# Maxima of two heads in one reduction, another deal of copies between engines, and another order of loads and routing steps in a fused attention and mixture-of-experts kernel

### What does this kernel compute?

```python
scores = np.where(mask, (q @ k.T) / 8, -1e9)          # 32 heads of 576 x 576, block-causal
attn = softmax(scores); x = attn @ v                   # -> x: 2304 tokens x 512
h = x @ w_in                                           # 512 x 1024
solu = h * softmax(h)
ln = (solu - mean) / sqrt(var + 1e-6) * g_ln
x = ln @ w_out                                         # 1024 x 512
logits = (x / |x|) @ (emb / |emb|).T / tau             # 8 experts
expert = argmax(logits); gate = softmax(logits)[expert]
out[tokens of e] = gate * (relu(x @ w1[e]) @ w2[e])    # w1: 8 x 512 x 1024, w2: 8 x 1024 x 512
```

### What does the change do?

In the attention, the maxima of heads A and B come from one reduction over two banks of scores (five reductions for each pair where there were nine); the scores of query tiles 3, 2 and 0 are computed in one go; tiles 2 and 0 share one masking product; the copy of unit 3 goes from ScalarE to VectorE, that of unit 5 from VectorE to ScalarE; the value tail is padded to 128 rows. In the dense layer's last tiles the routing steps of batches 0 and 1 go one by one between VectorE's eight dot products of a tile instead of after them, and the logits of tile 15 come from TensorE. Before the tables of slots, records of slots 0 to 2 are loaded, and part of the table steps comes earlier. SyncE then loads the record of slot 3, the first four weight steps of the second expert, the records of all later slots, and the other four steps. Before, all records from slot 2 on came before any of the second expert's weights.

```diff
+REGIONS = [("A3", 3, 512), ("B3", 3, 512), ("A2", 2, 384), ("B2", 2, 384), ("A0", 0, 128), ("B0", 0, 128),
            ("T4", 4, 576), ("A1", 1, 256), ("B1", 1, 256)]
 PCOLS = 3136
-BANK_READY = {"A2": NR1, "A0": NR1, "B2": NR1, "B0": NR1}
-BANK_MAX = {"A2": 4, "B2": 6}
+S_READY = {"A3": 2, "A2": 4, "A0": 4, "T4": 5, "A1": 7}
+SR = 7
+MAX_DONE = {"A3": 2, "B3": 2, "A2": 6, "A0": 6, "B2": 6, "B0": 6, "T4": 7, "A1": 9, "B1": 9}
+NORMS = ["A3", "B3", "A2", "A0", "B2", "B0", "T4", "A1", "B1"]
 
 UNITS = [[("A3", j) for j in range(4)], [("B3", j) for j in range(4)],
          [("A2", 0), ("A2", 1), ("A2", 2), ("A0", 0)], [("B2", 0), ("B2", 1), ("B2", 2), ("B0", 0)],
+TABLE = COL["orders"] + 1
+
+
+STAR_TILES, MORE_TILES, ROWED = 8, 14, 15
 AHEAD, LEAST = 2, 3
 REGION = N + 3 * P
 RECORDS = P + E * REGION
-ONEHOT, DEST, SHIFTED, GATED, STAR, LOGITS, TABLES = (5, 34, 54), (11, 43, 63), (14, 37, 57), (17, 46, 66), 22, 48, 98
+ONEHOT, DEST, SHIFTED, GATED, STAR, LOGITS, TABLES = (5, 34, 55), (11, 40, 64), (14, 43, 58), (17, 47, 67), 22, (44, 49), 100
 SPLITS = WCH // 2
-UNIT_ACT, UNIT_DVE = [0, 2, 3, 4], [1, 5, 6]
+UNIT_ACT, UNIT_DVE = [0, 2, 4, 5], [1, 3, 6]
...
@@ -432,25 +434,31 @@
             sp.wait_ge(s_rv, STAR)
             expert = sp.value_load(star_i[0:1, 0:1], min_val=0, max_val=E - 1)
             load_pairs(expert, 1, range(4))
-            store_rows(MORE_TILES, 0)
             sp.wait_ge(s_rec[0], 16 * STAR_TILES)
             load_records(0, expert * REGION + P, ld_rec[0])
+            store_rows(MORE_TILES, 0)
             store_rows(MORE_TILES + 1, 1)
+            load_pairs(expert, 1, (4,))
             store_rows(MORE_TILES + 2, 0)
-            load_pairs(expert, 1, range(4, 6))
+            load_pairs(expert, 1, range(5, SPLITS))
             sp.wait_ge(s_rec[1], 16 * (MORE_TILES - STAR_TILES))
             load_records(1, expert * REGION + 2 * P, ld_rec[1])
-            load_pairs(expert, 1, range(6, SPLITS))
             store_rows(TILES - 1, 1)
+            sp.wait_ge(s_rec[2], 16 * (TILES - MORE_TILES))
+            load_records(2, expert * REGION + 3 * P, ld_rec[2])
             sp.wait_ge(s_rv, TABLES)
-            sp.wait_ge(s_rec[2], 16 * (TILES - MORE_TILES))
-            for s in range(AHEAD, SCOLS):
-                load_records(s, entry(sp, "row0", s, 0, RECORDS - P), ld_rec[min(s, 4)])
-            with sp.Fori(1, E) as n:
-                expert = entry(sp, "expert", n, 0, E - 1)
-                n_slots = entry(sp, "n_slots", expert, 0, TILES + AHEAD)
-                with sp.If(n_slots > 0):
-                    load_pairs(expert, entry(sp, "eorder", expert, 1, E), range(SPLITS))
+            load_records(3, entry(sp, "row0", 3, 0, RECORDS - P), ld_rec[3])
+            orders = entry(sp, "orders", 0, 1, E)
+            expert = entry(sp, "expert", 1, 0, E - 1)
+            with sp.If(orders > 1):
+                load_pairs(expert, 2, range(4))
+            for s in range(4, SCOLS):
+                load_records(s, entry(sp, "row0", s, 0, RECORDS - P), ld_rec[4])
+            with sp.If(orders > 1):
+                load_pairs(expert, 2, range(4, SPLITS))
+            with sp.Fori(2, E) as n:
+                with sp.If(n < orders):
+                    load_pairs(entry(sp, "expert", n, 0, E - 1), n + 1, range(SPLITS))
             sp.wait_ge(s_z, 16)
             for u in range(2):
                 wait_reg(sp, st_x2[u], 16 * TILES // 2 + 16)
...
@@ -601,7 +610,7 @@
                 for name in names:
                     r = R[name]
                     width = REGIONS[r][2]
-                    act.wait_ge(max_done, n * NR + BANK_MAX.get(name, r + 1))
+                    act.wait_ge(max_done, n * NR + MAX_DONE[name])
                     nc.scalar.activation(prob[:, POFF[name]:POFF[name] + width], scores_of(name), ACT.Exp,
                                          bias=nmax[:, r:r + 1], accum_out=psum_[:, r:r + 1]).then_inc(exp_done, 1)
 
 
             def act_body(b, c, last):
                 i = both(b, c)
                 bank = lambda u: (NU * c + u) % 2
                 unit(i, 0, bank(0))
+                if not last:
+                    exps(i + 1, ["A3"])
                 unit(i, 2, bank(2))
                 if not last:
-                    exps(i + 1, ["A3", "B3"])
-                unit(i, 3, bank(3))
-                if not last:
-                    exps(i + 1, ["A2", "A0", "B2", "B0"])
+                    exps(i + 1, ["B3", "A2", "A0"])
+                    act.wait_ge(unit_ready, i * NU + 4)
+                    exps(i + 1, ["B2", "B0"])
                 unit(i, 4, bank(4))
+                unit(i, 5, bank(5))
                 split_hi(b, c)
                 if not last:
...
-            gate_exps(1)
+            x2T_out(15)
+            t_hi_out(16)
             act.wait_ge(st_lo, TILES)
             split_hi(0, star_set, (0,))
-            t_hi_out(16)
             chain(17, 1, lambda: split_hi(0, star_set, (1, 2)))
+            gate_exps(1)
             rows_out(16, 0)
             x2T_out(16)
             t_hi_out(17)
             act.wait_ge(xt_ready, 1)
             nc.scalar.activation(x_hi[:].rearrange("p k j -> p (k j)"), XTP0, ACT.Copy).then_inc(xt_hi, 1)
-            split_hi(0, star_set, (3, 4))
+            split_hi(0, star_set, (3, 4, 5))
             rows_out(17, 1)
 
             def xt_hi_out(s):
@@ -762,13 +774,12 @@
                 if order is not None:
                     split_hi(order, into, range(3, SPLITS))
 
-            split_hi(0, star_set, (5,))
             relu(0, 0)
             x2T_out(17)
             split_hi(0, star_set, (6,))
             ht_hi_out(0, 0)
+            split_hi(0, star_set, (7,))
             relu(0, 1)
-            split_hi(0, star_set, (7,))
             gate_exps(2)
             ht_hi_out(0, 1)
             xt_hi_out(1)
...
@@ -839,9 +852,17 @@
             def maxes(n, names):
                 for name in names:
                     r = R[name]
-                    dve.wait_ge(s_ready, n * NR + BANK_READY.get(name, r + 1))
-                    nc.vector.tensor_reduce(nmax[:, r:r + 1], scores_of(name), AX.X, ALU.max,
-                                            negate=True).then_inc(max_done, 1)
+                    dve.wait_ge(s_ready, n * SR + S_READY[name])
+                    if name == "T4":
+                        nc.vector.tensor_reduce(nmax[:, r:r + 1], scores_of(name), AX.X, ALU.max,
+                                                negate=True).then_inc(max_done, 1)
+                        continue
+                    width, apart = REGIONS[r][2], s_col["B" + name[1]] - s_col[name]
+                    at = s_col[name] % apart
+                    heads = s_flat.rearrange("p (h c) -> p h c", c=apart)
+                    from_a = s_col[name] // apart
+                    nc.vector.tensor_reduce(nmax[:, r:r + 2], heads[:, from_a:from_a + 2, at:at + width], AX.X, ALU.max,
+                                            negate=True).then_inc(max_done, 2)
 
             def inverses(n, g):
                 lo, hi = SUMS[g]
@@ -875,8 +896,8 @@
                                         ALU.subtract).then_inc(qk_lo, 1)
 
             dve.wait_ge(s_warm, 1)
-            first_group = [name for name, _, _ in REGIONS[:NR1]]
-            second_group = [name for name, _, _ in REGIONS[NR1:]]
+            first_group = ["A3", "A2", "A0"]
+            second_group = ["T4", "A1"]
             q_rest(0, 0)
             k_rest(0, 0)
             maxes(0, first_group)
@@ -894,6 +915,7 @@
                 unit(i, 1, bank(1))
                 if not last:
                     maxes(i + 1, first_group)
+                unit(i, 3, bank(3))
                 if ahead:
                     q_rest(i + 2, c % 2)
                 if not last:
@@ -902,7 +924,6 @@
                     k_rest(i + 2, c % 2)
                 if not last:
                     inverses(i + 1, 1)
-                unit(i, 5, bank(5))
                 unit(i, 6, bank(6))
                 if not last:
                     maxes(i + 1, second_group)
...
 
+            def begin(ins):
+                steps[0] += 1
+                ins.then_inc(s_rv, 1)
+
+            def settle():
+                dve.wait_ge(s_rv, steps[0])
                 dve.wait_ge(lg_ready, t - ROWED + 1)
                 step(V.tensor_copy(logits[:, t, :], LG[:, E * (t - ROWED):E * (t - ROWED) + E]))
-
-            def tables():
-
+                if t < TILES - 1:
+                    assert steps[0] == LOGITS[t - ROWED], steps
+
+            def slots_of():
+
+                settle()
                 step(V.tensor_tensor(count, last_of(2), base0, ALU.subtract))
                 step(V.tensor_tensor(size, count, least, ALU.max))
                 step(V.tensor_scalar(tmp_i[:, 0, :], size, float(P - 1), None, ALU.add))
...
@@ -1073,11 +1163,13 @@
                 step(V.tensor_tensor(end, start, n_sl, ALU.add), lag=1)
```

(170 more changed lines are left out.)

116 lines of the change are left out of this document (73 added, 43 removed).

### What did one profiled run look like?

How to read it: one execution, slowest core, us unless ns; L and a number is a source line. 1 busy time by engine, 2 the same in 40 slices (tenths; PEclk the granted TensorE clock), 3 DMA queues, 4 the chain that set the end, 5 groups by cost and what they waited for, 6 DMA issues and landing times.

```text
span 729.9 us, 14825 instructions
## 1 busy us (share of the span) xinstructions
PE 658.3 (90%) x4233; PEld 533.0 (73%) x4234; DVE 457.5 (63%) x1071; ACT 324.5 (44%) x698; POOL 222.8 (31%) x306
## 2 busy tenths in 40 slices
PE   2999999999899999999999787339999997999993
PEld 2888888887788888878787566227887875878772
DVE  5798898986359889899998935025222267363221
ACT  2677777776244444443444431034222256253120
POOL 3666667663003132212352523101111111111111
PEclk9999999999999999999999799759999999999998
DMA  5233443331201010100140221156111148340110
GB/s 159 75 105 110 126 121 103 99 87 43 116 29 59 29 57 29 57 31 29 58 160 29 73 87 29 32 173 217 43 43 43 43 160 274 121 156 29 43 44 23
DMA packets 33574, 61.01 MB, mean 84 GB/s; under 512 B 9713, under 2 KB 10865, under 8 KB 33410
## 3 DMA queue, kind: packets, MB, share of 16 engines
q1 hardware_dynamic: 29602, 50.06, 21.7%
q0 software_dynamic: 3936, 10.51, 4.4%
HBM read 47.24 MB, written 13.84 MB: 84 GB/s over the span
## 4 chain that ended last, share of the span: by engine, by line
PE 71%; DVE 11%; issue 4%; DMA 4%; SPq 4%; ACT 3%; POOL 1%; DVEq 0%; ACTq 0%; POOLq 0%
PE OE L1459 12%; PE HE L1459 11%; PE H L1356 11%; PE OUT L1366 8%; PE ring L1270 7%; PE O L1285 7%; PE S L1259 6%; DVE dot L958 4%; DMA raw<-in_w 3%; PE S L1252 2%; PE HTP L1453 2%; SPq L317 2%; PE TR L1386 2%; SPq L427 2%; ACT wx L689 1%
## 5 line engine op out<-in xcount | busy, mean ns | idle before, releaser
L1459 PE MATMUL OE<-wx,t_hi 128*128 (+1 forms) x320 | 104.6, 408 | 8.5 <-DVE t_lo L1143 6.9
L1459 PE MATMUL HE<-wx,x_hi 128*128 (+1 forms) x320 | 104.4, 408 | 1.1 <-DVE x_lo L1138 0.8
L498 POOL TENSOR_SCALAR prob<-prob,rinv 128x512 f32<-128x512 f32 (+2 forms) x144 | 84.3, 605 | 61.5 <-DVE rinv L851 61.5
L1366 PE MATMUL OUT<-wx,t_hi 128*128 128x512 f32 x288 | 93.0, 405 | 5.9 <-DVE t_lo L948 5.9
L958 DVE SCALAR_TENSOR_TENSOR dot<-x,emb_b 128x512 bf16<-128x512 f32 x128 | 94.4, 790 | 0.0
L605 ACT ACTIVATE prob<-S,nmax 128x512 f32<-128x512 f32 (+2 forms) x144 | 77.9, 561 | 33.2 <-DVE nmax L843 33.2
L1356 PE MATMUL H<-wx,x_hi 128*128 128x512 f32 x288 | 82.4, 408 | 2.2 <-DVE x_lo L918 1.9
L1124 DVE TENSOR_TENSOR wx<-raw,wx 128x1024 f32 (+1 forms) x40 | 47.9, 1222 | 48.4 <-ACT wx L689 40.3
L843 DVE TENSOR_REDUCE nmax<-S 128x1 f32<-128x512 f32 (+2 forms) x144 | 65.8, 510 | 12.8 <-PE S L1262 11.6
L1459 PEld LDWEIGHTS OE<-wx,t_hi 128*128 128x128 f32 x320 | 57.9, 191 | 20.2 <-issue 8.3
L1459 PEld LDWEIGHTS HE<-wx,x_hi 128*128 128x128 f32 x320 | 58.0, 190 | 18.3 <-issue 7.7
(11 more groups left out here) (198 smaller groups left out, 1187.2 us busy)
## 6 DMA issues: line engine op xcount, KB each, us to landing
raw<-in_w SPq DMA_DIRECT2D x40, 512.0 KB, 4.4
k_raw<-in_kT SPq DMA_DIRECT2D x16, 288.0 KB, 3.2
x_rows<-x SPq DMA_DIRECT2D x18, 256.0 KB, 2.3
vm<-in_v_main SPq DMA_DIRECT2D x16, 256.0 KB, 2.5
wraw<-in_w_moe SPq DMA_DIRECT2D x16, 256.0 KB, 3.2
x_rows_ahead<-x SPq DMA_DIRECT2D x14, 256.0 KB, 2.1
q_raw<-in_qT SPq DMA_DIRECT2D x16, 144.0 KB, 3.0
q_raw<-in_qT SPq DMA_DIRECT2D x16, 128.0 KB, 2.8
```

Of the source, the lines that this page charges most:

```text
L498: nc.gpsimd.tensor_scalar(p, p, rinv[:, r:r + 1], 1.0, ALU.mult, ALU.mult).then_inc(norm_done, 1)
L1366: last = T.matmul(OUT[:], x[:, k, :], w[:, 2 * KD + k, :], start=(k == 0 and n == 0), stop=(k == KF - 1 and n == 2))
L1459: mm = T.matmul(to, x[:, k, :], wx[:, bass.ds(par, 1), part, chunk, :].rearrange("p o n -> p (o n)"), start=(first and n == 0), stop=(last ...
```

### How fast was the old version?

| what | value |
|---|---|
| time, median of 3 | 731.27 us (728.58 to 731.49) |
| the profiled execution's own time | 731.86 us |
| its span | 729.9 us |
| busy in the span | PE 658.3, DVE 457.5, ACT 324.5, POOL 222.8 us |
| mean granted TensorE clock | 0.967 |
| attention, 30 to 200 us | PE busy 167.13 of 170, DVE 136.99, ACT 116.20, POOL 95.90 |
| dense layer, 200 to 315 us | PE busy 115.00 of 115, DVE 96.60 |
| dense to expert slots, 335 to 500 us | PE busy 126.30 of 165, granted clock 0.89 |
| expert slots, 500 to 550 us | PE busy 49.71 of 50 |
| expert slots to the end, 600 to 730 us | PE busy 113.55 of 130 |

### Faster or slower?

Change in run time: -2.9%.

The kernel with the change takes 709.48 us (median of 4 runs, 708.84 to 710.82) beside 731.38 us for the kernel before in the same session: the ratio is 0.9712, with a 95% interval of 0.9690 to 0.9735. It is 21.9 us faster, inside the forecast range of 706 to 726 us and further down than its middle, 715 us.

The account below looks back on a forecast made before the run. TensorE was taken to bound nearly all of the kernel, except the passage to the expert slots. Terms of 10 us (loads), 2 us (tables) and 4 us (tile 15, waits) summed to 16 us: 715 us predicted, range 706 to 726.

Parts of the forecast that it names:

- the routing steps: Dense layer's last tiles: short steps placed between VectorE's dot products are off the path while TensorE is full; worth nothing.
- the order of loads: Passage to the expert slots: second expert's first weights ahead of later records start slot 3 at 487 instead of 497: 10 us.
- earlier tables: After slot 0's output: about a third of the 6 us of table steps moves ahead, 2 us.
- tile 15's logits with shorter waits around the first expert's weights: Before the slots: tile 15's dots leave VectorE ahead of a 2.87 us wait, with shorter weight waits; estimated 4 us.
- The attention gains nothing: Attention: almost nothing from joined maxima and re-dealt copies; VectorE has slack, TensorE loses under 1 us of work.
- The way to the other side: Attention: tighter handovers stall TensorE 1.5 us for each of 16 pairs, 24 us, giving 739 us; slower given 0.05.

### Why was the prediction right, and where its sizes were not?

**Main cause.** The change is 21.9 us faster because TensorE stands still less between tile 12 of the dense layer and the fourth expert slot. By the two traces slot 0 starts 9.0 us earlier (413.00 instead of 422.04), slot 2 14.4 us (445.30 instead of 459.73), slot 3 24.1 us (472.94 instead of 497.00), and the span ends 22.4 us earlier. Before the change, at the starts of slots 0 and 2:

```profile
422.04 0.62 PE L1459 MATMUL HE<-wx,x_hi 128*128 128x512 f32 x2
...
459.73 0.73 PE L1459 MATMUL HE<-wx,x_hi 128*128 x2 [0.85 <-DVE x_lo L1138]
```

Each of three parts, undone alone in the changed kernel, costs about 5 to 6 us: with the second expert's weights loaded after the slot records the kernel took 715.29 us, with the routing steps behind the dot products 714.33 us, with tile 15's logits back on VectorE 714.90 us, beside 709.48 us with the whole change (the three were measured in another session, in which the kernel before took 731.03 us instead of 731.38). That is 5.8, 4.8 and 5.4 us. These three must not be added up. From tile 11's second product to slot 0 TensorE takes 86.9 us before the change and 79.4 with it (77.8 in two kernels that do not differ from it there), 85.2 with the routing steps behind the dots and 84.1 with tile 15's logits on VectorE: either one undone takes back more than half of what is gained there.

A further 5.4 us lie between the starts of slots 0 and 2 (37.7 us before, 32.3 after), and none of the three parts makes them: with one part undone the stretch takes 30.2, 32.5 and 33.8 us. Most of it is slot 0, from its start to that of slot 1: 20.7 us before, 16.4 us in the changed kernel and in all three with one part undone. The traces show what went: before, SyncE issued the last two of the first expert's eight weight steps behind its wait for the second batch's records, which took 11.0 us; ScalarE's split then waited 3.97 us for a weight step, with the high parts in order behind it, and TensorE waited 3.02 us. The change issues these steps ahead of that wait. SyncE, ScalarE and TensorE before:

```profile
425.64 0.92 SPq L422 DMA_DIRECT2D raw<-in_w  x2
```

```profile
430.06 1.06 ACT L689 ACTIVATE wx<-raw 128x1024 fp32r<-128x1024 f32 x1 [3.97 <-DMA raw<-in_w]
```

```profile
432.54 0.83 PE L1459 MATMUL OE<-wx,t_hi 128*128 128x512 f32 x2 [3.02 <-DVE t_lo L1143]
```

SyncE and TensorE after:

```profile
404.18 4.78 SPq L424 DMA_DIRECT2D raw<-in_w  x3
```

```profile
421.36 0.70 PE L1578 MATMUL OE<-wx,t_hi 128*128 128x512 f32 x2 [0.47 <-DVE t_lo L1241]
```

This is read from the traces; no run changed these loads alone.

**The sum was near in part by luck.** I had added up 10 us for the order of loads, 2 us for earlier tables, 4 us for tile 15's logits with shorter waits around the first expert's weights, and nothing for the routing steps. The order was worth about half of its term, and the routing steps, at nothing, measured 4.8 us; the two errors lie on opposite sides. The tables' 2 us came out: from slot 0's output on VectorE to the finished tables it is 6.9 us before (442.7 to 449.6) and 5.0 after (429.3 to 434.4).

**The attention gains nothing: right in the number, not in the reason.** I said that VectorE has slack there and that TensorE would lose under 1 us of work. The attention part alone gave a ratio of 1.0003 (0.9982 to 1.0024). But both engines did lose work. The stretch from 30 to 190 us, whose columns are the length, then busy time and instructions of PE, PEld, DVE, ACT and POOL, granted clock, share of the DMA engines and GB/s: first before, then with the attention part alone.

```profile
30.00:190.00 160.00, 159.04 (x1873) 132.59 (x1870) 133.25 (x319) 112.91 (x334) 94.23 (x159) 1.00 0.37 108
```

```profile
30.00:190.00 160.00, 154.92 (x1831) 130.12 (x1826) 129.77 (x261) 111.01 (x334) 93.08 (x156) 1.00 0.38 108
```

TensorE is busy 4.1 us less, VectorE 3.5 us less. A pair of heads nevertheless takes as long, 10.28 us instead of 10.24 (the mean of twelve pairs, by the starts of the scores of query tile 4: 48.14 to 171.53 us with the attention part, 49.03 to 171.93 before). The maxima by form, first before, then in the changed kernel, and from that kernel a row of TensorE's waits from 40 to 190 us (total, times, longest) and a stretch of the chain of waits, show where the 4 us went:

```profile
L843 DVE TENSOR_REDUCE nmax<-S 128x1 f32<-128x512 f32 x28 | 18.0, 686 | 0.6
```

```profile
L864 DVE TENSOR_REDUCE nmax<-S 128x2 f32<-128x1024 f32 x14 | 17.1, 1225 | 2.7 <-PE S L1372 2.5
```

```profile
PE O L1393 <- DVE probT L877: 2.8, 13, 0.3
```

```profile
115.33 0.90 PE S L1362 x12
...
116.62 0.82 DVE nmax L864
...
117.81 0.69 DVE probT L877
...
118.55 1.09 PE O L1393 x16
```

A joined maximum of two heads takes 1225 ns where one head took 686, so two cost 1372: VectorE saves 147 ns on that one. But TensorE now hands all scores of three tiles over in one go and then waits, once in each pair, until VectorE has finished the last maximum and copied unit 3. The chain, which from 100 to 121 us lay on TensorE alone before, now runs over VectorE for the length of a maximum and a copy, 0.82 and 0.69 us. What TensorE no longer does comes back as idle time, most of it this wait: 2.8 us in 13 waits. That the joined handover is what makes this wait is read from the chain; no run took it apart.

**The order of loads: right mechanism, mis-sized term.** I put the loading of the second expert's first weights ahead of the slot records at 10 us; it measured 5.8 us when undone and 5.4 us when done alone in the kernel before (ratio 0.9931, 0.9910 to 0.9952). That the wait would move from slot 2's first half to the second half of its output, and end with the last record, was right. So was the time from the tables to the last record: 30.9 us forecast, 30.8 measured. Three things were left out. From the last record's issue to slot 3's start I had put 6.5 us, and the trace has 7.8 us (465.19 to 472.94). The products after the wait start at the lower of TensorE's two clock levels, 1.2 and 2.4 GHz: the granted clock is 0.50 from 468.7 to 471.5 us, after the 12.99 us without a product, and 0.98 from 471.5 to 476; two products of the same size take 1.05 us at 470.16 and 0.62 at 472.94. Next, 1.8 us of the 10 came from elsewhere in the change: from the tables to slot 3 it is 47.4 us before (449.6 to 497.0) and 45.6 in the changed kernel with the records first again (434.4 to 480.0), for the register reads that the weights need now stand before the records; from the last record to the first weight step it was 2.8 us before (478.47 to 481.28) and is 0.7 there. And the second half of the weights now arrives while slot 3 already runs: with the records first slot 3 starts 7.1 us later than after the change, but only 5.4 us remain at the end of the span. ScalarE's timeline after the change shows this, where the relu of slot 3 stands in order behind a split whose weights had still to land:

```profile
476.54 1.06 ACT L700 ACTIVATE wx<-raw 128x1024 f32 x1 [2.39 <-DMA raw<-in_w]
478.09 0.60 ACT L752 ACTIVATE scr<-HE 128x512 f32<-128x512 f32 x1 [0.49 <-issue]
```

That the last record and not the first weights sets the start of slot 3 now is shown by a kernel in which these weights are issued 12 records later: it took 708.62 us beside 709.48, with the 12.99 us of waiting cut in two (7.56 and 5.09 us), and slot 3 started only 1.2 us later.

The last record lands 1.69 us after its issue by the chain, and 1.9 us after it VectorE goes on, for 1 KB. The Trainium skill, in "DMA: Bandwidth & Descriptors", section "Anatomy of one DMA", states a fixed cost of about 2.0 us for a DMA on GpSimd's path, whatever its size; this load, on SyncE's queue, comes near it. The next record is issued 1.1 us after the last, before that one has landed, so it is the 1.1 us of issue for each record that adds up.

**Routing steps between the dot products: the step of the prediction that failed.** The change puts the short routing steps of the batches one by one between VectorE's dot products instead of behind them. I said they are off the path while TensorE is full, and put them at nothing. With the steps behind the dots again, the changed kernel took 714.33 instead of 709.48 us. That is 4.8 us. TensorE was not full: its second product of tile 12 waited 1.06 us before the change and not at all after it.

```profile
348.41 0.73 PE L1366 MATMUL OUT<-wx,t_hi 128*128 128x512 f32 x2 [1.06 <-DVE t_lo L948]
```

The chain of waits of the kernel before, at tile 12, shows the way: VectorE's dot products (L958), its last routing step there (L1027), ScalarE's gate exponential (L683), then in order its scaled rows (L665) and the high parts (L673), then VectorE's low parts and TensorE.

```profile
339.80 5.12 DVE dot L958 x14
...
345.28 0.24 DVE rt L1027
...
345.70 0.70 ACT x L665
...
347.15 0.49 ACT t_hi L673
...
347.66 1.07 DVE t_lo L948 x2
```

ScalarE's timelines there, first of the kernel before, then after:

```profile
345.54 0.26 ACT L683 ACTIVATE rt<-rt 128x64 f32<-128x64 f32 x1 [4.46 <-DVE rt L1027]
```

```profile
341.15 0.26 ACT L694 ACTIVATE rt<-rt 128x64 f32<-128x64 f32 x1 [1.73 <-DVE rt L1082]
```

Seven of the eight dots stand in this chain and take 5.1 us. A step of 0.2 us behind them is small, but ScalarE, which needs its result, is held up by the dots before it: 4.46 us before, 1.73 after. The gain is not in VectorE's busy time but in what the other engines, in order, hang on. In the same way the best experts of the second batch came late for TensorE's counts: 2.42 us of waiting with the steps behind the dots, 0.66 between them. With the steps behind the dots tile 12's second product starts 13.4 us after tile 11's instead of 11.9, and tile 16's 16.6 us after tile 15's instead of 13.3: 4.9 us at the two places.

**Tile 15's logits: right, too small.** I put the move of these logits to TensorE, with shorter waits around the first expert's weights, at 4 us together. With the dots of tile 15 back on VectorE the kernel took 714.90 us, 5.4 more: TensorE waited 5.72 us for tile 16's rows, whose variance came behind the dots, and 0.43 us with the change. The waits around the first expert's weights come on top: they are most of the 4.2 us by which slot 0 got shorter.

**The way to the other side did not happen.** Stalls of TensorE in the attention of 1.5 us for each pair of heads were the risk that I named. The recorded waits of TensorE for the copy of unit 3 are at most 0.3 us each, about its own saving for a pair.

### What carries over to other kernels?

Where a long run of small transfers, each with an address from a register, stands in one issuing queue, work out when the last one is issued (here 24 times 1.1 us), and see what waits for all of them: putting urgent loads ahead moves the wait to that next point, and the gain is the work between the two points less what comes late behind them. A short step behind long ones on an in-order engine costs its consumer the long ones; put it where its consumer needs it, even if its own engine's busy time stays the same. And less work on the engine that bounds a loop gives nothing if the same edit gathers its handovers into one long wait for the next engine.

### What did the runs show of the hardware that I had not expected?

The first products of the dense layer, after a pause of 1.92 us of TensorE, ran at different granted clocks in kernels that do not differ there. The stretch from 193 to 199 us, columns as above, in the changed kernel, and in the one that differs from it only in SyncE's loads some 240 us later:

```profile
193.00:199.00 6.00, 5.67 (x27) 4.68 (x28) 2.19 (x7) 2.48 (x5) 1.68 (x2) 1.00 0.01 3
```

```profile
193.00:199.00 6.00, 5.69 (x18) 4.56 (x19) 2.17 (x7) 2.13 (x4) 1.67 (x2) 0.72 0.01 3
```

The granted clock is 1.00 in one, the level of 2.4 GHz throughout, and 0.72 in the other, part of the stretch at the lower level of 1.2 GHz; and tile 0's second product starts at 201.68 and at 203.25 us. So 1 to 2 us between two profiles of this kernel can be the clock alone: the changed kernel's lead of 1.1 us over the kernel before at that place (201.68 and 202.80) is no gain of the attention. Nor does such a lead last: slot 0 starts at 413.00 us in both kernels of the two rows, with granted clocks of 0.83 and 1.00 from 404 to 414 us. The Trainium skill, in "TensorE: Matmul & The Clock Gate", Part 1, says that the number of slow products at a start varies from run to run of the same kernel; these rows show the like after a pause in the middle, between two kernels that do not differ there.
